# GpSimd's two subtractions of a pair together, then its three folds; later inversions; one unread product fewer a step

**Profile.** How to read it: one execution, slowest core, us unless ns; L and a number is a source line. 1 busy time by engine, 2 the same in 40 slices (tenths; PEclk the granted TensorE clock), 3 DMA queues, 4 the chain that set the end, 5 groups by cost and what they waited for, 6 DMA issues and landing times.

```text
span 935.4 us, 13919 instructions
## 1 busy us (share of the span) xinstructions
PE 868.4 (93%) x4844; PEld 723.7 (77%) x4844; DVE 496.2 (53%) x1439; ACT 387.7 (41%) x724; POOL 321.6 (34%) x284
## 2 busy tenths in 40 slices
PE   6589999969989899798999899999999999999998
PEld 5378878745666666575777799989998999889897
DVE  5998985899696947536274434314223422332121
ACT  4467767556765656623283412303111221222010
POOL 4688887768675757802111220000000000000000
PEclk8699999978979897868999999999999999999999
DMA  9340000051443542304656150022002200000001
GB/s 189 55 149 10 25 1 24 24 192 59 156 136 102 203 134 83 112 23 148 236 214 225 52 222 1 1 90 90 1 1 90 90 0 0 0 0 0 34 11 56
DMA packets 58614, 75.78 MB, mean 81 GB/s; under 512 B 34416, under 2 KB 34416, under 8 KB 58544
## 3 DMA queue, kind: packets, MB, share of 16 engines
q1 hardware_dynamic: 53168, 63.11, 20.7%
q0 software_dynamic: 3296, 11.27, 3.6%
q10 hardware_dynamic: 2080, 0.52, 0.2%
HBM read 63.62 MB, written 11.27 MB: 80 GB/s over the span
## 4 chain that ended last, share of the span: by engine, by line
PE 70%; POOL 11%; ACT 5%; issue 5%; DVE 5%; SPq 3%; DMA 1%; ACTq 0%; DVEq 0%; POOLq 0%
PE bank L1736 17%; PE bank L1738 16%; PE bank L1737 16%; PE bank L1802 5%; PE bank L1901 3%; POOL ex L748 3%; PE bank L1731 3%; PE bank L1772 2%; POOL fold L733 2%; PE bank L1790 2%; PE bank L1916 2%; POOL sc L738 2%; DVE tops L1266 2%; PE bank L1885 1%; DVE fold L1270 1%
## 5 line engine op out<-in xcount | busy, mean ns | idle before, releaser
L1266 DVE MAX8 tops<-fold 128x8 f32<-128x288 f32 x432 | 174.1, 448 | 20.3 <-POOL fold L743 20.3
L1736 PE MATMUL bank<-xT,w1h 128*128 128x384 f32 x384 | 129.6, 338 | 2.8 <-POOL w1l L862 1.8
L1738 PE MATMUL bank<-xT,w1h 128*128 128x384 f32 x384 | 129.2, 336 | 0.0
L1737 PE MATMUL bank<-xT,w1l 128*128 128x384 f32 x384 | 129.1, 336 | 0.0
L1149 ACT ACTIVATE hT<-bank 128x384 fp32r<-128x384 f32 x96 | 46.9, 491 | 196.4 <-PE bank L1738 196.3
L1270 DVE MATCH_REPLACE8 fold<-tops,fold 128x288 f32<-128x288 f32 x288 | 125.1, 444 | 0.0
L1673 DVE SCALAR_TENSOR_TENSOR hT<-bank,hT 128x384 fp32r<-128x384 f32 x96 | 52.9, 557 | 127.7 <-ACT hT L1149 127.3
L1802 PE MATMUL bank<-v_one,attT 128*128 128x65 f32 (+1 forms) x800 | 100.0, 288 | 19.6 <-ACT av L947 17.6
L1802 PEld LDWEIGHTS bank<-v_one,attT 128*128 128x128 f32 (+1 forms) x800 | 92.2, 201 | 31.8 <-ACT attT L940 23.0
L1738 PE MATMUL bank<-w2l,hT 128*128 128x512 f32 x288 | 112.3, 390 | 0.0
L1737 PE MATMUL bank<-w2h,hT 128*128 128x512 f32 x288 | 112.3, 390 | 0.0
(11 more groups left out here) (287 smaller groups left out, 1508.3 us busy)
## 6 DMA issues: line engine op xcount, KB each, us to landing
w_raw<-in_moe_w_dram SPq DMA_DIRECT2D x92, 512.0 KB, 6.3
q_raw<-in_q_dram SPq DMA_DIRECT2D x18, 128.0 KB, 2.9
v_one<-in_v_dram SPq DMA_DIRECT2D x18, 128.0 KB, 3.6
out_dram<-x_tok SPq DMA_DIRECT2D x9, 256.0 KB, 2.0
y_dram<-zero POOLq DMA_DIRECT2D x2, 1024.0 KB, 6.7
w_early<-in_moe_w_dram SPq DMA_DIRECT2D x4, 512.0 KB, 9.4
y_dram<-b_ys POOLq DMA_DIRECT2D x7, 256.0 KB, 4.9
k_raw<-in_k_dram SPq DMA_DIRECT2D x6, 256.0 KB, 3.6
```

What stands on the lines that cost most here:

```text
L1266: return nc.vector.max(out=found[:, ::-1] if i else found, in_=fold_of(k)[:, j, i, :])
L1736: nc.tensor.matmul(dst, high_lhs, high_rhs, start=start, stop=False)
L1737: nc.tensor.matmul(dst, low_lhs, high_rhs, start=False, stop=False)
L1738: return nc.tensor.matmul(dst, high_lhs, low_rhs, start=False, stop=stop)
```

**Old kernel.**

| what | value |
|---|---|
| median of 3 runs | 936.61 us |
| the profiled execution | 937.48 us, its span 935.4 us |
| busy share of the span | PE 93%, DVE 53%, ACT 41%, POOL 34% |
| DVE MAX8 (L1266) | 432 times, 174.1 us, 448 ns each |
| DVE MATCH_REPLACE8 (L1270) | 288 times, 125.1 us, 444 ns each |
| POOL subtraction `mask` (L748) | 70 times, 98.8 us, 1412 ns each |
| POOL `fold_least` (L733) | 35 times, 49.5 us, 1414 ns each |
| granted clock of PE, 200 to 250 us | 0.81 |

**Task.**

```python
# attention: 2 batches, 8 heads, 576 rows, 64 columns; only the 32 largest scores of a row count
scores = scale * np.matmul(q, k.transpose(0, 1, 3, 2))
kth = np.partition(scores, -32, axis=-1)[..., -32:-31]
scores = np.where(scores >= kth, scores, -1e9)
attn = np.exp(scores - np.max(scores, axis=-1, keepdims=True))
attn = attn / (np.sum(attn, axis=-1, keepdims=True) + 1e-09)
x = concat_heads(np.matmul(attn, v))               # 1152 x 512
# mixture 1: each row goes to the one expert of 8 with the largest logit
logits = x @ w_gate + modality_bias[modality_id]
x = gate_w * (relu(x @ w1[e]) @ w2[e])             # e = argmax(logits), 512 -> 1024 -> 512
# mixture 2: every row through all 4 experts, weighted
out = sum(p[:, e:e+1] * (relu(x @ w1b[e]) @ w2b[e]) for e in range(4))
```

**Change tried.** GpSimd's loop over the heads g did one subtraction and two folds at an even g, and one subtraction and the last fold at an odd g. Now it does the subtractions of both heads of a pair and then all three folds of the pair three further on. `add_to_sums` stands after the subtraction of g % 8 = 2 in place of before that of g % 8 = 3. The division of most tiles moves from ahead of the subtraction of g % 8 = 5 to behind that of g % 8 = 7, and VectorE's inversion for them moves one pair on; in tiles 2 and 7 (`SOON`) the inversion stays and the division moves ahead of the folds. The transposes of the first two finished tiles come one step later, and each step with unread products has one fewer.

```diff
-            return next((t for t in range(T - 1) if p == t * H + (22, 22, 19, 23, 23, 23, 23, 20)[t]), None)
+            return next((t for t in range(T - 1) if p == t * H + (23, 23, 19, 23, 23, 23, 23, 20)[t]), None)
...
-            for k in range(1, FOLDS):
-                pool.wait_ge(folded, 3 * k)
-                fold_least(k)
-                fold_other(k)
-                fold_most(k)
-                if k == 1:
-                    split_q(1)
+            pool.wait_ge(folded, 3)
+            fold_least(1)
+            fold_other(1)
+            fold_most(1)
+            split_q(1)
+            fold_least(2)
+            fold_other(2)
+            fold_most(2)
             for g in range(ON_DVE):
                 k = g // 2 + FOLDS
                 if g % H == H // 2 and (g + H // 2) // H + 1 < T:
                     split_q((g + H // 2) // H + 1)
+                mask(g)
+                t = (g - H - 2) // H
+                if g % H == 2 and t >= 0:
+                    add_to_sums(t)
                 t = (g - H - 3) // H
-                if g % H == 3 and t >= 0:
-                    add_to_sums(t)
-                if g >= H + 4 and g % H in (4, 5) and (g % H == 4) == (t in SOON):
+                if t in SOON and g % H == 3:
                     divided(t)
-                mask(g)
-                if k < PAIRS:
-                    if g % 2 == 0:
-                        fold_least(k)
-                        fold_other(k)
-                    else:
-                        fold_most(k)
+                t = (g - H - 7) // H
+                if t >= 0 and t not in SOON and g % H == 7:
+                    divided(t)
+                if g % 2 == 1 and k < PAIRS:
+                    fold_least(k)
+                    fold_other(k)
+                    fold_most(k)
...
                 t = (g0 - H - 4) // H
-                if t >= 0 and t in SOON and g0 % H == 4:
+                if t in SOON and g0 % H == 4:
                     between[2] = invert(t)
-                if t >= 0 and t not in SOON and g0 % H == 6:
+                t = (g0 - 2 * H) // H
+                if t >= 0 and t not in SOON and g0 % H == 0:
                     between[0] = invert(t)
...
-                return 4 - (p // H == SPLIT) - ((p - AV_LAG) // H == SPLIT)
+                return 3 - (p // H == SPLIT) - ((p - AV_LAG) // H == SPLIT)
```

**After the run.** The edit saved 3.7% of the run time.

The kernel after took 900.5 us (median of 4 runs, 900.09 to 903.28), the kernel before beside it 935.99 us: ratio 0.9628, 95% interval 0.9573 to 0.9683, so about 35 us faster. The profiled execution took 900.44 us, with a span of 898.6 us.

The account below looks back on a forecast made before the run. The prediction took a loop between GpSimd, ScalarE and TensorE to bound the attention stage, with no engine full. From 936.6 us, less 22 of VectorE's waits, plus 2 for late divisions, it gave about 917 us, 80% range 897 to 937.

Parts of the forecast that it names:

- The loop loses one to two microseconds a pair where it rules: Attention stage: the loop of GpSimd's subtractions and folds, ScalarE's copies and TensorE's halves shortens by one to two us a pair.
- A third of VectorE's 66.2 us of waits is gained: Attention stage: of VectorE's waits at inversions (45.9 us) and for folds (20.3 us), a third counts as gain, 22 us.
- TensorE being nearly full later on: Later in the attention stage: TensorE, busy 46.84 of 50 us at a granted clock of 0.90, caps the gain.
- The later inversion removes most of the 45.9 us of VectorE's wait there, but not its worth: VectorE's inversions, one pair later: most of the 45.9 us wait goes, but VectorE would next have waited for the following pair's folding.
- One product fewer is part of what lets the gain through: TensorE up to step 41: one product dropped in 31 steps, 0.49 us each, 15 us, partly letting other engines' gain through.
- The late divisions cost 2 us: GpSimd: most tiles' division now stands behind the subtraction that TensorE's next transposes need, costing perhaps 2 us.
- A falling clock could make it slower: First 200 us: fewer products lower TensorE's clock, stretching operations, and late divisions hold transposes: 948 us; slower by over 1%, 0.10.

**Why the prediction had the right side and range, and about half of the gain.**

Forecast: 917 us, 897 to 937. Measured: 900.5 us.

**The main cause is where GpSimd's odd subtraction stands.** It frees the score buffer for ScalarE's next copy, and before the change two folds of 1.41 us that had to wait for a copy of the half before it stood ahead of it in GpSimd's fixed order. So buffer, copy, TensorE's half, two copies, two folds and the subtraction formed a ring, 8.65 us a pair at 74 us into the trace; in the kernel after, a pair there takes 7.60 us, with VectorE busy all the time. The order alone, put into the old kernel, brought it from 935.4 to 913.9 us, and ScalarE's waits for subtractions from 66.2 to 9.9 us. And with everything of the change kept but that subtraction put behind the three folds, the kernel took 946.6 us, 46 us more than with it ahead, with a pair at 10.18 us. Added one after the other the parts give: order, 935.4 to 913.9 us; later inversions, to 905.6; one product fewer, to 900.5.

**"The loop loses one to two microseconds a pair where it rules": right for the whole change, at the low end; less for the order alone.** The pair at 74 us went from 8.65 to 7.60 us, 1.05 us. Over the stage, 36.5 us in 36 pairs is 1.0 us a pair. The order alone brought 21.5 us, 0.6 us a pair: with it TensorE, still at four products, soon sets the pace (busy 50.00 of 50 us from 100 to 150 us).

**"A third of VectorE's 66.2 us of waits is gained": this is the step that was mis-sized.** No working stood behind the third. The waits fell by 36.5 us, to 29.7, which is 55%, and the span fell with them by 36.8 us. VectorE's work did not change (496.2 and 493.6 us). These two waits tell the time of all the kernels tried: the order alone took 25.2 us of them away and shortened the profiled span by 24.0 us; the order with three products 31.6 and 32.6; the order with late inversions 30.3 and 31.5; late inversions alone 6.9 and 8.5; one product fewer alone 2.0 and 3.6; the odd subtraction behind the folds added 6.5 and 8.5. One reason that the prediction gave for so small a share, TensorE being nearly full later on, held less back than it thought: from 250 to 300 us TensorE went from 46.84 to 49.20 us busy of 50 while its granted clock rose from 0.90 to 0.97, and from 200 to 250 us the clock went from 0.81 to 1.00. The same five pairs, from one copy of a first half to another (242.31 to 302.37 us before, 221.88 to 275.62 after), took 60.06 us with TensorE busy for 56.90 at a clock of 0.91, and then 53.74 us with TensorE busy for 52.52 at 0.97. A high busy share read at a low clock hid room. The Trainium skill says in Perfetto Trace Analysis, Identifying the Most-Contended Engine, that matmul busy time is no good measure of how near TensorE is to its limit; the trace agrees, as a TensorE busy for 95% of those five pairs still went through them 6.3 us faster.

**"The later inversion removes most of the 45.9 us of VectorE's wait there, but not its worth, since VectorE next waits for folds": right in the old kernel, but in the new one most of that wait goes by the order.** Alone in the old kernel the later inversion took 26.3 us of wait away and 19.4 us came back at the folds; the time fell by 0.8%, about 8 us. With the order alone, and every inversion at its old place, the wait was 16.9 us already, and of the 29.0 us that went only 3.8 came back at the folds (24.1 us after 20.3). The later inversion on top of that, with four products, brought the wait to 12.7 us and the kernel from 913.9 to 905.6 us.

**"One product fewer is part of what lets the gain through": right, and its size is now known.** Alone in the old kernel it did nothing (ratio 0.9995). With the new order and old inversions it went from 913.9 to 907.1 us; on top of both other parts, from 905.6 to 900.5. Only when the ring no longer sets the pace does TensorE, at four products busy 49.74 of 50 us, set it from 100 to 150 us: VectorE was busy 43.69 us of that stretch with four products and 49.03 us with three.

**"The late divisions cost 2 us": not seen.** The part of the change that holds them gained in each kernel that it was put in (by about 8, 8 and 7 us), so a cost of their own is not measured; and the trace after has no wait of TensorE for a divided tile from GpSimd, where the one before had one of 1.7 us.

**"A falling clock could make it slower": the clock did fall in one run, and that run was not slower.** With one product fewer in the old kernel the granted clock from 100 to 150 us was 0.93 and not 1.00, and the kernel took the same time. In the kernel after it is 1.00 there, with TensorE busy 49.23 of 50 us (46.58 in that run). From 150 to 200 us it is 0.76 against 0.95 before; the traces show the routing of mixture 1 in that stretch, and no run here separates what this cost.

What stays open: late inversions and three products were not tried together in the old order, so how these two act there is not known.

**What to carry to other kernels.**

When two engines wait for each other by similar amounts (here GpSimd 66.1 us for ScalarE's copies and ScalarE 66.2 us for GpSimd's subtractions), look for a ring and list what stands in it on each in-order engine. Work that the next round of the ring does not need, put behind the operation that frees the buffer, is gained back a pair at a time. A large wait elsewhere can be a shadow of the ring: VectorE's 45.9 us at the inversions fell to 16.9 by the order alone. The Trainium skill advises in Perfetto Trace Analysis, Optimization Strategy, to find what blocks the engine that one optimizes for and make that dependency start sooner; here that dependency started sooner by an exchange of places, with no work removed, and it brought 21.5 us of the 35. A saving on an engine that does not set the pace can measure as nothing until the ring is short (one product fewer: nothing alone, 5 to 7 us after): try it again then.

**What the runs showed of the hardware that was not expected.**

Very short operations of VectorE on two arrays can last until a GpSimd operation beside them ends. The timeline of the kernel after:

```profile
241.95 1.42 POOL L733 TENSOR_TENSOR fold<-sc,fold 128x576 f32<-128x576 f32 x1
...
242.24 1.15 DVE L1373 TENSOR_TENSOR b_lg_a<-logits,b_lmax 128x8 f32<-128x8 f32 x1
...
243.44 1.42 POOL L738 TENSOR_TENSOR sc<-fold 128x576 f32<-128x576 f32 x1
...
243.86 1.03 DVE L1376 SCALAR_TENSOR_TENSOR b_lg_a<-b_lg_a,ecol_less 128x8 f32<-128x8 f32 x1
```

Eight elements a partition took 1.15 and 1.03 us, and both ended within 0.03 us of GpSimd's operation (242.24 + 1.15 = 243.39 against 241.95 + 1.42 = 243.37; 244.89 against 244.86). The second of them, on the same eight elements, took 0.16 us in the kernel before, in a gap of GpSimd's between 269.69 and 271.65 us:

```profile
270.19 0.16 DVE L1373 SCALAR_TENSOR_TENSOR b_lg_a<-b_lg_a,ecol_less 128x8 f32<-128x8 f32 x1
```

The Trainium skill says in SBUF — State Buffer, SBUF: two separate sides, that VectorE's operations with two inputs in SBUF and GpSimd's share a pair of ports that one of them holds for a whole instruction; these rows agree. MAX8, which reads one array, kept about its length (448 ns before, 452 ns after), although GpSimd was busy for a larger share of the stage beside it (276 of 369 us before, 276 of 334 after).
